# The last chunk of a dense layer made as dims by tokens, its router logits formed between its products, its rows turned back behind them

**Profile.** How to read it: one execution, slowest core, us unless ns; L and a number is a source line. 1 busy time by engine, 2 the same in 40 slices (tenths; PEclk the granted TensorE clock), 3 DMA queues, 4 the chain that set the end, 5 groups by cost and what they waited for, 6 DMA issues and landing times.

```text
span 644.4 us, 10822 instructions
## 1 busy us (share of the span) xinstructions
PE 627.0 (97%) x3307; PEld 554.2 (86%) x3307; DVE 409.2 (64%) x739; ACT 392.1 (61%) x602; POOL 369.4 (57%) x260
## 2 busy tenths in 40 slices
PE   8899999999999998999999999999999989999996
PEld 6789999999999988888888888888878879889885
DVE  6687768686777777343335777336777347777682
ACT  3466777777778779454445665446656354767761
POOL 3467889898989864365555444554445643322221
PEclk9799999999999999999999999999999999999999
DMA  7876778695969752254355544463535575999810
GB/s 172 147 159 163 160 178 186 151 230 130 233 136 200 165 133 76 51 168 130 114 139 155 163 127 164 133 218 125 161 117 149 197 242 165 398 397 399 289 55 26
DMA packets 98076, 111.18 MB, mean 173 GB/s; under 512 B 36849, under 2 KB 63819, under 8 KB 98044
## 3 DMA queue, kind: packets, MB, share of 16 engines
q1 hardware_dynamic: 95522, 106.12, 58.8%
q0 software_dynamic: 1600, 3.10, 1.3%
q10 hardware_dynamic: 922, 1.57, 1.2%
HBM read 76.58 MB, written 13.45 MB: 140 GB/s over the span
## 4 chain that ended last, share of the span: by engine, by line
PE 59%; issue 20%; POOL 12%; DVE 3%; DMA 3%; ACT 1%; SPq 1%; POOLq 1%; DVEq 0%; ACTq 0%
PE value_ps L739 14%; POOL wo_lo L1701 7%; PE bank L953 7%; PE work_ps L695 6%; PE score_ps L721 5%; PE score_ps L716 5%; POOL wi_lo L1697 4%; PE bank L991 4%; PE bank L813 3%; PE bank L964 3%; PE work_ps L680 2%; PE bank L941 1%; PE bank L822 1%; PE bank L824 1%; PE bank L823 1%
## 5 line engine op out<-in xcount | busy, mean ns | idle before, releaser
L1668 POOL TENSOR_TENSOR probs_lo<-probs,probs_hi 128x772 fp32r<-128x772 f32 x84 | 159.7, 1904 | 36.0 <-ACT probs L1068 35.9
L1701 POOL TENSOR_TENSOR wo_lo<-raw_rows,wo_hi 128x512 fp32r<-128x512 f32 x48 | 62.2, 1296 | 89.5 <-ACT wo_hi L1136 89.3
L1326 DVE TENSOR_REDUCE half_max<-work_ps 128x1 f32<-128x384 f32 x180 | 96.4, 553 | 23.3 <-PE work_ps L695 18.1
L1066 ACT ACTIVATE probs_hi<-score_ps 128x768 fp32r<-128x768 f32 x96 | 78.4, 817 | 52.8 <-PE score_ps L721 52.2
L1429 DVE TENSOR_TENSOR gf<-bank,sig 128x512 f32<-128x512 f32 x48 | 33.2, 692 | 100.3 <-ACT sig L1148 100.3
L1697 POOL TENSOR_TENSOR wi_lo<-raw_rows,wi_hi 128x512 fp32r<-128x512 f32 x48 | 71.1, 1481 | 43.3 <-ACT wi_hi L1089 41.3
L1148 ACT ACTIVATE sig<-bank 128x512 f32<-128x512 f32 x48 | 28.7, 598 | 104.2 <-PE bank L813 104.2
L1068 ACT ACTIVATE probs<-score_ps 128x768 f32<-128x768 f32 x96 | 77.8, 810 | 0.0
L822 PE MATMUL bank<-wo_hi,g_hi 128*128 128x512 f32 x188 | 73.1, 389 | 0.0
L823 PE MATMUL bank<-wo_lo,g_hi 128*128 128x512 f32 x188 | 73.1, 389 | 0.0
L824 PE MATMUL bank<-wo_hi,g_lo 128*128 128x512 f32 x188 | 73.1, 389 | 0.0
(11 more groups left out here) (202 smaller groups left out, 1323.6 us busy)
## 6 DMA issues: line engine op xcount, KB each, us to landing
w_raw<-in_moe_w SPq DMA_DIRECT2D x8, 2048.0 KB, 13.8
raw_rows<-in_moe_w_in SPq DMA_DIRECT2D x48, 256.0 KB, 2.8
raw_rows<-in_moe_w_out SPq DMA_DIRECT2D x48, 256.0 KB, 2.6
w_raw<-in_moe_w SPq DMA_DIRECT2D x16, 512.0 KB, 3.7
w_more<-in_moe_w SPq DMA_DIRECT2D x4, 2048.0 KB, 13.9
q_hh<-hi_rows SPq DMA_DIRECT2D x30, 192.0 KB, 3.5
expert_rows<-pad_rows SPq DMA_DIRECT2D x19, 257.0 KB, 5.1
raw_q<-in_q SPq DMA_DIRECT2D x16, 192.0 KB, 3.5
```

The lines of the kernel that those rows point to most:

```text
L1326: dve.tensor_reduce(half_max[a][:, x, h:h + 1], ps, AX.X, ALU.max).then_inc(work_free, 1)
L1668: pool.tensor_tensor(probs_lo[s % RING][:], probs[s % 2][:], probs_hi[s % RING][:].bitcast(F32), ALU.subtract).then_inc(probs_ready, 1)
L1701: pool.tensor_tensor(wo_lo[:, s, :], raw_out[:, s, :], wo_hi[:, s, :].bitcast(F32), ALU.subtract).then_inc(wo_ready, 1)
```

**Timings so far.**

| | before |
|---|---|
| time, median of 3 runs | 648.35 us (647.61 to 648.83) |
| the profiled execution's own time | 646.26 us |
| its span | 644.4 us |
| PE busy | 627.0 us (97%) |
| DVE, ACT, POOL busy | 409.2, 392.1, 369.4 us |
| PE's share of the chain that ended last | 59% |

**Task.**

```python
x = attn_out.transpose(0, 2, 1, 3).reshape(B * S, H * D)   # 1536 tokens x 512
h = x @ w_in; x = (h * sigmoid(h)) @ w_out                 # 512 -> 2048 -> 512
do_compute = x @ w_skip > 0                                # others pass unchanged
xc = x[do_compute]; logits = xc @ w_gate                   # 8 experts
e_idx = argmax(logits); probs = softmax(logits)
for e in range(8):                                         # 512 -> 1024 -> 512 each
    y[mask_e] = gate_w[mask_e] * (relu(xc[mask_e] @ w1[e]) @ w2[e])
out[do_compute] = xc + y
```

**Modification.**

- In the last chunk the second dense product has the output weights as the stationary operand and g as the moving one, so an accumulator holds 128 dims by 512 tokens. The same number of matmuls is made. Each accumulator is copied once to `yt` and goes straight into the logits (`logits_of`), which stand between the last tile's products (`finish_dims`).
- The 16 transposes now turn `yt` back into rows of `y` (`turn_back`); three of the four groups stand between the logits and the last ranks, the fourth behind these.
- `choose_last` reads the logits in PSUM, `place_last` forms only what `chosen` needs before the first two `chosen`. The ranks that earlier tiles add are counted ahead (`ranks_so_far`), before the last tile's products, with the expert's base row in the sum.
- Group 0's choice and ranks are used one or two f tiles earlier: its ranks between tiles 42 and 43, its places behind DVE's tile 42; POOL makes one scatter per f tile from tile 42, then two behind each of the last two tiles.
- Splits of the first expert's second weights move into the handover, PE no longer waits there for the plan of overflow rows, and the second expert's rows are turned in the middle of the first expert's second product. The load of the third expert's first weights is issued behind that of the early rows.

```diff
...
-        last_turn_ps = (turn_ps, h_ps[0], h_ps[1], acc_ps[0])
+        back_ps = (acc_ps[2], h_ps[0], h_ps[1], acc_ps[3])
+        last_logits = turn_ps[:, 0:TT * (E + 1)].rearrange("p (t e) -> p t e", e=E + 1)
...
-            load_first(2)
             sp.wait_ge(rows_out, 16 * (NT - TT))
             sp.dma_start(early_rows, expert_rows[0:P, :]).then_inc(early_rows_in, 16)
+            load_first(2)
...
+            def project_turned(n, f_is_first, s):
+                pe.wait_ge(wo_ready, n + 3)
+                pe.wait_ge(g_ready, n + 1)
+                for d in range(DT):
+                    dims = slice(d * P, (d + 1) * P)
+                    pe.matmul(acc_ps[d][:], wo_hi[:, s, dims], g_hi[:, s, :], start=f_is_first, stop=False)
+                    pe.matmul(acc_ps[d][:], wo_lo[:, s, dims], g_hi[:, s, :], start=False, stop=False)
+                    last = pe.matmul(acc_ps[d][:], wo_hi[:, s, dims], g_lo[:, s, :], start=False, stop=False)
+                last.then_inc(out_done, 1)
...
+                for t in range(TT):
+                    last = pe.matmul(last_logits[:, t, :], yt[:, d, t * P:(t + 1) * P], wgs[:, d, :],
+                                     start=(d == 0 and t == 0), stop=(d == DT - 1 and t == TT - 1))
                 return last
...
+            def first_ranks():
...
+                pe.wait_ge(routed_ready, 1)
+                end = GROUPS[0].stop
+                rk = rank_ps[:, 0:end, :]
+                pe.matmul(rk, upper_bf[:], routed[:, GROUPS[0], :], start=True, stop=False)
+                for t in range(end - 1):
+                    last = pe.matmul(rk[:, t + 1:end, :], ones_bf[:], routed[:, t:t + 1, :].to_broadcast([P, end - t - 1, E]),
+                                     start=False, stop=(t == end - 2))
+                last.then_inc(ranks_full, 1)
...
+            def ranks_so_far():
+                pe.wait_ge(rows_ready, 1)
+                rk = rank_ps[:, 0:TT + 1, :]
+                pe.matmul(rk[:, 0:TT, :], ones_bf[:], index_bf[:].unsqueeze(1).to_broadcast([P, TT, E]), start=True, stop=False)
+                pe.matmul(rk[:, TT, :], ones_bf[:], routed[:, 0, :], start=False, stop=False)
+                for t in range(GROUPS[0].stop):
+                    count = TT + 1 if t else TT
+                    pe.matmul(rk[:, 0:count, :], ones_bf[:], routed[:, t:t + 1, :].to_broadcast([P, count, E]), start=False, stop=False)
+            def last_ranks():
+                pe.wait_ge(routed_ready, 2)
+                rk = rank_ps[:, 0:TT + 1, :]
+                pe.matmul(rk[:, 0:TT, :], upper_bf[:], routed[:, GROUPS[1], :], start=False, stop=False)
+                for t in range(TT):
+                    last = pe.matmul(rk[:, t + 1:TT + 1, :], ones_bf[:],
+                                     routed[:, NT - TT + t:NT - TT + t + 1, :].to_broadcast([P, TT - t, E]),
+                                     start=False, stop=(t == TT - 1))
                 last.then_inc(ranks_full, 1)
...
+                    out_of(n - 1, False, 1)
...
-                    project(n, False, False, 0)
...
+                    out_of(n, False, 0)
...
+                with pe.Fori(1, 5 if last else FT // 2) as i:
...
-                    ranks_of(0)
+                    n = FT * NCH - 6
+                    hidden(n, c, 0)
+                    out_of(n - 1, False, 1)
+                    first_ranks()
+                    hidden(n + 1, c, 1)
+                    out_of(n, False, 0)
...
-            def finish_tile(t):
-                rows = slice(t * P, (t + 1) * P)
-                pe.matmul(acc_ps[t][:], g_hi[:, 1, rows], wo_hi[:, 1, :], start=False, stop=False)
-                pe.matmul(acc_ps[t][:], g_hi[:, 1, rows], wo_lo[:, 1, :], start=False, stop=False)
-                pe.matmul(acc_ps[t][:], g_lo[:, 1, rows], wo_hi[:, 1, :], start=False, stop=True).then_inc(last_done, 1)
...
+            def finish_dims(d):
+                dims = slice(d * P, (d + 1) * P)
+                pe.matmul(acc_ps[d][:], wo_hi[:, 1, dims], g_hi[:, 1, :], start=False, stop=False)
+                pe.matmul(acc_ps[d][:], wo_lo[:, 1, dims], g_hi[:, 1, :], start=False, stop=False)
+                if d == 0:
+                    pe.wait_ge(g_ready, FT * NCH)
+                pe.matmul(acc_ps[d][:], wo_hi[:, 1, dims], g_lo[:, 1, :], start=False, stop=True).then_inc(last_done, 1)
+            ranks_so_far()
+            pe.wait_ge(wgs_in, 32)
             pe.wait_ge(wo_ready, FT * NCH + 2)
-            pe.wait_ge(g_ready, FT * NCH)
-            pe.wait_ge(wgs_in, 32)
-            finish_tile(0)
-            finish_tile(1)
-            last_turn(0)
-            finish_tile(2)
-            last_turn(1)
-            last_logit(0)
-            finish_tile(3)
-            last_turn(2)
-            last_logit(1)
-            last_turn(3)
-            last_logit(2)
-            last_logit(3).then_inc(logit_full, 1)
-            ranks_of(1)
+            pe.wait_ge(g_hi_ready, FT * NCH)
+            finish_dims(0)
+            finish_dims(1)
+            pe.wait_ge(yt_act, 1)
+            logits_of(0)
+            finish_dims(2)
+            pe.wait_ge(yt_dve, 1)
+            logits_of(1)
+            finish_dims(3)
+            pe.wait_ge(yt_act, 2)
+            logits_of(2)
+            pe.wait_ge(yt_dve, 2)
+            logits_of(3).then_inc(logit_full, 1)
+            for t in range(TT - 1):
+                turn_back(t)
+            last_ranks()
+            turn_back(TT - 1)
...
+                    if f == turn_at:
+                        turn_rows(1, 0, 1)
...
+                    if n == 1:
+                        pe.wait_ge(plan_ready, 1)
...
-                turn_rows(n + 1, it + (b + 1) // XB, (b + 1) % XB)
+                if n:
...
-                second_product(n, s)
+                second_product(n, s, 4 if n == 0 else None)
...
+                    pe.wait_ge(yt_back, t + 1)
                     pe.wait_ge(chosen_ready, t + 1)
...
-            pe.wait_ge(rows_ready, len(GROUPS))
-            pe.wait_ge(plan_ready, 1)
...
+                if not more:
+                    split_wo(n, turn, s)
...
+            def last_dims(d):
+                act.wait_ge(last_done, d + 1)
+                act.copy(yt[:, d, :], acc_ps[d][:]).then_inc(yt_act, 1)
+            def last_rows(t):
+                act.wait_ge(turn_full, t + 1)
+                act.copy(y[:, NT - TT + t, 0:DM], back_ps[t][:]).then_inc(yt_back, 1)
+            act.wait_ge(early_in, 16 * FT)
+            last_dims(0)
+            high_second(0, 0, 0, 0)
+            last_dims(2)
+            for k in (1, 2):
+                high_second(0, 0, 0, k)
+            for t in range(TT - 1):
+                last_rows(t)
+            exponentials_of(1)
+            last_rows(TT - 1)
+            high_second(0, 0, 0, PIECES - 1)
...
-            act.wait_ge(early_in, 16 * FT)
-            for k in range(PIECES):
-                high_second(0, 0, 0, k)
...
+            def choose_last():
+                ts = GROUPS[1]
+                lg, skip = last_logits[:, :, 0:E], last_logits[:, :, E]
+                dve.wait_ge(logit_full, 1)
+                beside(dve.tensor_scalar(passed_by[:, ts], skip, 0.0, float(E * E), ALU.is_le, ALU.mult))
+                then(dve.tensor_reduce(lmax[:, ts], lg, AX.X, ALU.max))
+                beside(dve.tensor_tensor(index_c[:], each(cst[:, C_I8:C_I8 + E], TT), wide(passed_by[:, ts]), ALU.add))
+                then(dve.tensor_tensor(is_max[:, ts, :], lg, wide(lmax[:, ts]), ALU.is_equal))
+                beside(dve.scalar_tensor_tensor(cand[:, ts, :], is_max[:, ts, :], -float(E), each(cst[:, C_I8:C_I8 + E], TT),
+                                                ALU.mult, ALU.add))
+                then(dve.scalar_tensor_tensor(cand_c[:], is_max[:, ts, :], -float(E), index_c[:], ALU.mult, ALU.add))
+                then(dve.tensor_reduce(first[:, ts], cand_c[:], AX.X, ALU.min))
+                dve.tensor_tensor(routed[:, ts, :], cand[:, ts, :], wide(first[:, ts]), ALU.is_equal).then_inc(routed_ready, 1)
+                dve.tensor_tensor(below[:, ts, :], lg, wide(lmax[:, ts]), ALU.subtract).then_inc(below_ready, 1)
+                beside(dve.tensor_tensor(hot[:, ts, :], cand[:, ts, :], wide(first[:, ts]), ALU.is_equal))
+                then(dve.tensor_scalar(computed[:, ts], skip, 0.0, None, ALU.is_gt))
+                then(dve.tensor_scalar(skipped[:, ts], computed[:, ts], -float(NOWHERE), float(NOWHERE + E * P), ALU.mult, ALU.add))
...
+            def place_last():
+                ts = GROUPS[1]
+                dve.wait_ge(ranks_full, 2)
+                then(dve.tensor_tensor(ranks[:, ts, :], rank_ps[:, 0:TT, :], hot[:, ts, :], ALU.mult))
+                then(dve.tensor_reduce(near[:, ts], ranks[:, ts, :], AX.X, ALU.add))
+                def choose_rows(t):
+                    one = slice(NT - TT + t, NT - TT + t + 1)
```

(165 more changed lines are left out.)

**Effect.** New time over old: 0.9935, so faster.

The changed kernel takes 644.79 us (median of 6 runs, 643.31 to 645.01); the kernel before takes 648.24 us (6 runs, 647.61 to 649.67): ratio 0.9935, 95% interval 0.9919 to 0.9951, so 3.45 us less. In a second comparison of the same two kernels it was 645.16 against 648.30 us, ratio 0.9949 (0.9936 to 0.9962), 3.14 us less. The profiled execution of after took 644.73 us by its own time, with a span of 642.8 us.

What follows compares the result with a forecast made beforehand. PE was taken to bound the handover between the last dense tile and first expert; savings 1.9 + 0.5 - 0.5 + 0.9 + 0.3 = 3.1 us, off 648.35, gave 645.2 us, range 643.9 to 647.0.

Steps and rivals of the forecast that it cites:

- Logits straight behind the products, 1.9 us: Last dense tile: with the 16 turns no longer ahead of the logits, the 8.6 us stage takes 6.7, saving about 1.9 us.
- DVE's chain about 1.5 us, filled by three groups of turns, 0.5 us gained: PE's 2.05 us idle while DVE picks experts: chain shortens to 1.5 us, turns fill most of it, about 0.5 us goes.
- One group of turns behind the ranks, 0.5 us lost: Handover, behind the ranks: one group of turns is left there on PE, costing about 0.5 us.
- Ranks, places and early rows, 0.9 us gained: This 2.5 us handover stretch loses 0.9 us: chosen matrix comes a few DVE links sooner, covered by the early rows' product.
- The 3.85 us of choosing stay: Choosing, late in the handover before the first expert: its 3.85 us were to remain unchanged.
- The start, 0.3 us: Start of the handover: part of the wait for g's low part goes, saving 0.3 us.
- The experts run without gaps, so it reaches the end: Experts behind the handover: PE runs there without gaps, so the 3.1 us saved should reach the kernel's end.
- The rival: Last dense tiles: POOL's scatters delay a weight split by one f tile, 5.4 us come back, 650.6 us; slower 0.07.

**Why the prediction held, and where its sum was wrong.**

The forecast was 645.2 us, by a handover that is 3.1 us shorter between the last dense tile and the first expert; the change measured 644.79 us against 648.24 us, and 645.16 against 648.30 us.

**The main cause is the order of work in the handover, with one wait of DVE taken out behind it.** From the last tile's first product to the first expert's first product the kernel before needs 17.83 and 19.26 us in two traces, the changed one 15.71 and 15.70 us. The granted clock fell in all four, so the clean comparison is between traces in which it stayed at 1.00: 17.08 us in the kernel before with its idle PE time filled by nine products that nothing reads, against 14.46 us in the changed kernel with logits 126 columns wide and 14.37 us with the second expert's rows turned earlier. At the same clock the new order is 2.6 to 2.7 us shorter there, and 2.9 to 3.3 us shorter up to the third expert (43.97 against 41.05 and 40.63 us).

That most of the gain does not come from the earlier tiles' ranks, places and scatters is shown by putting these back: the kernel still took 645.80 us, ratio 0.9960 (0.9945 to 0.9975). That the clock alone is not enough is shown by the kernel before with the filled idle time: it stayed at 648.45 us (ratio 1.0001, 0.9987 to 1.0015), since PE then waited 0.9 us for DVE, held up until the last scatter had landed. The changed kernel has no such wait. Putting that wait alone back into it was not tried. An estimate from the first traces: the last scatter landed 19.5 us behind the last tile's first product before, and 19.3 us behind it after (by 538.65 us). Kept, the wait would have held DVE's low parts from 535.01 to 538.65 us, so the low part that the first expert's second product needs would have come 3.6 us later too, at 544.8 instead of 541.2 us, and PE's second product with it, instead of at 542.2 us. That is 25.5 us behind the last tile's first product, as in the kernel before. The moved weight splits and the dropped wait of PE for the plan were not tested one by one.

Term by term:

- *Logits straight behind the products, 1.9 us.* Measured 8.57 to 6.80 us, 1.8 us. Right.
- *DVE's chain about 1.5 us, filled by three groups of turns, 0.5 us gained.* The chain took 1.4 us (logits' end at 526.27, experts chosen at 527.66). But the 12 turns took 2.53 us, and the last ranks started 2.53 us behind the logits, later than the 2.05 us of before: minus 0.5 us. This is the step that failed. A group of four turns was put at 0.5 us, near the 0.44 us that four took before at a full clock; the granted clock was 0.50 from 526.3 to 529.7 us, right behind 1.84 us of logits with 9 columns. In the two variants whose clock stayed at 1.00 the same turns took 1.47 and 1.51 us, as long as DVE's chain.
- *One group of turns behind the ranks, 0.5 us lost.* 0.93 us, at the same clock; 0.5 us would be right at the full one.
- *Ranks, places and early rows, 0.9 us gained.* 2.5 us to 1.0 us, 1.5 us, but not for the reason given, that the 0/1 matrix comes sooner: in the trace used, the choosing followed the early rows without a wait, so the matrix held nothing up (with the idle time filled and the clock at 1.00 it held PE up for 0.24 us). The ranks became 0.5 us shorter (0.59 to 0.12 us), since the earlier tiles' share is counted ahead. The other 1.0 us is the clock: the early rows' product took 1.91 us at 0.50, behind 2.05 us of an idle PE, and 0.89 us after.
- *The 3.85 us of choosing stay.* 3.57 us after; 5.26 us in a second trace of before, where the low clock lasted till past 536 us. One trace had shown the cheap case.
- *The start, 0.3 us.* The 0.46 us wait became 0.26 us of ranks counted ahead: 0.2 us.
- *The experts run without gaps, so it reaches the end.* Not wholly. From the first expert's first product to the third expert the changed kernel needs 26.6 us, before 25.8 us: 0.8 us is given back, 0.6 us of it a wait of PE for DVE in the second expert, whose rows are turned at 545.2 us, no sooner than before (544.8 us). With these rows turned ahead of the first expert's second product the wait was gone, but PE waited 0.3 us for the rows' transfer; the stretch fell by 0.34 us and the median (644.64 us) did not resolve it.

So two errors about the clock went opposite ways: the turns that were to be hidden ran slowly, and the work behind the old idle time ran faster again. That the forecast came within 0.4 us is therefore partly luck: against the trace that the sum was built on, the handover became 2.1 us shorter, not 3.1, and 0.8 us of that was given back.

The rival, a slip of one f tile by the earlier ranks and scatters, did not happen: the ranks follow the choice by 1.1 us, and the weight split behind the first scatter ends at 499.65 us, about 0.5 us before PE's product that reads it.

What stays open: the traces with a low clock in both kernels differ by only 1.3 to 2.7 us up to the third expert, the medians by 3.1 and 3.5 us. The mean granted clock of each timed run, over the whole run, goes with a part of it: its median is 0.989 over 44 runs of the kernel before and 0.992 over 12 of the changed one. At 0.989 in both, the median times are 648.26 us (21 runs) and 645.75 us (4 runs), 2.5 us apart. How much of the rest is the clock is not shown; the kernel before with its idle time filled also ran at 0.992 and was no faster.

**What to carry to other kernels.**

When PE idles for a chain of another engine, put into the gap what PE must do anyway, and then look for the second limit: here it was DVE's wait for scatters, which by the estimate above would have eaten the gain had it stayed. Price small products near an idle stretch or a run of narrow rows at both levels of the granted clock, and take more than one trace before a row near a clock change is used as a price. A lead of PE reaches the end only if the engines that feed the next stage get their inputs earlier too.

**What the runs showed of the hardware.**

- The granted clock fell in the kernel before in both traces while PE was idle, 1.6 and 1.1 us after it had gone idle (from a mean of 0.85 and 0.92 in the stretch from 529 to 530 us), and stood at 0.50 for about 3.4 us in one and 6.8 us in the other.
- It also fell with PE busy in every stretch, within 0.4 us of the end of the logits of 9 columns, in three of four traces with that order (0.50 for about 3.4 us each); in the fourth, and in one with 126 columns, it stayed at 1.00. What decides was not settled.
- Turns of 128x128 took 0.11 to 0.13 us each at the full clock, and 0.21 us in the trace where the clock stood at 0.50 through all twelve of them.
- A transfer that an engine waits for can be off the chain and still set a floor: the last scatter landed 19.5 us behind the last tile's first product before and 19.3 us after, though PE's work between became 2.1 us shorter.
